# Soft MoE, then top-2 MoE: other rooms for rows and weights, halved weights made in the front, late zero pieces, products of zeros in waits

### What does this kernel compute?

```python
x = conv(x, softmax(weight))            # 7 causal taps, one set per head; 14336 rows of 192
logits = x @ phi                        # 32 slots, 4 per expert
slot_input = softmax(logits, 0).T @ x
slot_out[e] = relu(slot_input[e] @ w1[e]) @ w2[e]          # 8 experts, F = 1024
x = softmax(logits, 1) @ slot_out       # the rows that the second MoE sees
noisy = x @ w_gate + log1p(exp(x @ w_noise)) * noise
top2, weights = two best experts of 8 of each row, softmax of their logits
out = sum over the two of weights * (relu(x @ t_w1[e]) @ t_w2[e])
```

### What does the change do?

The convolved rows lie in `stage1` and `gate_room` and no longer in the tile of the halved weights, so all eight halved matrices can be made inside the 14 steps. All sixteen slot weight matrices have other rooms and another order of loads. Nine of the fifteen zero pieces are issued behind the first-layer weights of the second MoE. The first three groups of transposes (`quads`) move from ahead of the last pair of experts to behind it. TensorE gets products of zeros that nobody reads (`keep_clock`, 384 columns each) in seven places of the program. Cut to its core:

```diff
-    MAX_AT = {0: 0, 1: 1, 2: 2, 4: 3, 8: 4, 9: 5, 10: 6, 11: 7}
-    HIGH_AT = {2: (0,), 4: (1,), 5: (2,), 6: (3,), 12: (4,), 13: (5,), 14: (6, 7)}
-    LOW_AT = {3: (0,), 5: (1,), 6: (2,), 7: (3,), 13: (4,), 14: (5, 6, 7)}
+    MAX_AT = {0: 0, 1: 1, 2: 2, 3: 3, 6: 4, 7: 5, 8: 6, 9: 7}
+    HIGH_AT = {2: (0,), 3: (1,), 4: (2,), 5: (3,), 8: (4,), 9: (5,), 10: (6,), 11: (7,)}
+    LOW_AT = {3: (0,), 4: (1,), 5: (2,), 6: (3,), 9: (4,), 10: (5,), 11: (6,), 12: (7,)}
...
-        xc = w2hl[:, 0:E // 2, :, :].rearrange("p e j d -> p (e j d)").bitcast(F32).rearrange(
-            "p (a t d) -> p a t d", a=2, t=CH)
-        noise_raw = a3_f[0:T, 2 * FJ * D:2 * FJ * D + P * E]
+        xc = [room.rearrange("p (t d) -> p t d", t=CH)
+              for room in (stage1[:, 0:CH * D], gate_room[:, 2 * ST * P:2 * ST * P + CH * D])]
+        noise_raw = stage1[0:T, CH * D:CH * D + P * E]
...
-        w1_rooms = [r1, r2, x1, x2, gr2, cv1, gr1, r1]
-        w1_again_rooms = [r1, stage2[:, 0:2 * F], a3_f[:, 0:2 * F], a3_f[:, 2 * F:4 * F], r2, x1, cv1, x2]
+        x0, x1, x2 = ring[:, 0:2 * F], ring[:, 4 * F:6 * F], ring[:, 2 * F:4 * F]
+        g1, g2 = gate_room[:, 0:2 * F], gate_room[:, 2 * F:4 * F]
+        b1, b2 = a3_f[:, 0:2 * F], a3_f[:, 2 * F:4 * F]
+        s1, cv1 = stage2[:, 0:2 * F], cv_room[:, 0:2 * F]
+        w1_rooms = [x1, s1, x2, x0, cv1, g2, b1, b2]
+        w1_again_rooms = [b1, b2, r1, s1, cv1, r2, x1, x2]
-        w2_rooms = t2_rooms + [r2[:, 0:W2N], x1[:, 2 * F - W2N:2 * F], gr2[:, 0:W2N], cv1[:, 0:W2N]]
+        w2_rooms = [stage2[:, 2 * F:2 * F + W2N], g1[:, 0:W2N], stage1[:, 0:W2N], stage1[:, W2N:2 * W2N],
+                    x1[:, 2 * F - W2N:2 * F], s1[:, 0:W2N], g2[:, 0:W2N], cv1[:, 0:W2N]]
@@ sync (the queue of loads) @@
-            load_w1(0)
-            load_w1(1)
-            load_w1(4)
...
-            for k in range(6, T // 8 + 1):
-                zero_out(k)
             sp.wait_ge(cv_ps, 8 * (NSB - 1))
+            load_w1(0)
+            sp.wait_ge(w2_lo, 6)
+            load_w1(1)
+            load_w2(0)
+            sp.wait_ge(cv_ps, 8 * NSB)
             load_w1(2)
-            sp.wait_ge(cv_ps, 8 * NSB)
             load_w1(3)
+            load_w1(4)
+            sp.wait_ge(w2_lo, 8)
+            load_w1(6)
+            load_w1(7)
+            sp.wait_ge(g_ps, STEPS - 2)
             load_w1(5)
             sp.wait_ge(lg_ps, STEPS)
-            load_w1(6)
-            for e in range(3):
-                sp.wait_ge(w2_lo, 5 + e)
-                load_w2(e)
+            load_w2(1)
+            sp.wait_ge(g_ps, STEPS)
+            load_w2(2)
+            load_w2(3)
             sp.wait_ge(w1s_used, 2)
-            load_w1(7)
             load_w2(4)
-            sp.wait_ge(w2_lo, 8)
-            load_w2(3)
-            sp.wait_ge(w1s_used, 4)
             load_w2(5)
...
                 sp.dma_start(w1_again(e), t_w1_v[e]).then_inc(w1_in[e], 16)
+            for k in range(6, T // 8 + 1):
+                zero_out(k)
@@ vector, behind the merge @@
-            low_half(5)
             c_sum(STEPS - 2)
             c_sum(STEPS - 1)
-            low_half(6)
-            low_half(7)
...
-            for q in range(QUADS_H):
-                turned_c(q)
+            turned_c(0)
@@ tensor @@
             for e in range(0, E, 2):
-                if e == E - 2:
-                    for q in range(QUADS_H):
-                        quads(q)
-                    pe.wait_ge(hilo_ready, 1)
...
-            quads(QUADS_H)
+            quads(0)
...
-            quads(QUADS_H + 1)
-            for e in range(E):
-                if 0 < e <= QGROUPS - QUADS_H - 2:
-                    quads(QUADS_H + 1 + e)
+            quads(1)
+            pe.wait_ge(hilo_ready, 1)
...
+            for n, e in enumerate(range(E)):
+                if 0 < n <= QGROUPS - 2:
+                    quads(n + 1)
...
+            def keep_clock(n, bank):
+
+                for _ in range(n):
+                    t_.matmul(ps[:, bank, 0:2 * D], zero16[:, 0:P], zero16[:, 0:2 * D], start=True, stop=True,
+                              skip_group_check=True)
+            keep_clock(3, 1)
             pe.wait_ge(sor_ready, 1)
...
+            keep_clock(3, 1)
             pe.wait_ge(so_ready, 4)
...
+            keep_clock(4, 1)
             pe.wait_ge(gbd_ready, 1)
...
                 mm.then_inc(gl_ps, 1)
+                keep_clock(2, 1)
...
+            keep_clock(10, 4)
             pe.wait_ge(part_max, E + 1)
             t_.matmul(ps[:, 5, 0:P], sc(SC_L1M).to_broadcast([P, P]), ident[:, :], start=True, stop=True).then_inc(max_ps, 1)
+            keep_clock(14, 4)
             pe.wait_ge(gl_late, 2)
...
             pe.nop().then_inc(tab_ps, 1)
+            keep_clock(34, 1)
```

More of the change, by code:

```diff
@@ L70, in soft_then_top2_moe @@
     QGROUPS = T // 16
-    QUADS_H = 3
     GATE_PARTS = ((0, 3 * 16), (3 * 16, T))
@@ L201, in soft_then_top2_moe @@
         cut = [3 * 4 * P]
+        so_rows = carve(D)
+        cut = [2 * F]
         h_t = carve(FJ * E * (NS + SL)).rearrange("p (j x) -> p j x", j=FJ)
-        so_rows = carve(D)
-        cut = [4 * F]
-        h_rows = carve(BANK)
+        h_rows = stage1[:, 2 * FJ * D:2 * FJ * D + BANK]
         a_halves = cT_room.bitcast(F16).rearrange("p (i k f) -> p i k f", i=E // 2, k=2)
@@ L252, in cT @@
             return cT4[:, q, :] if q < 3 else (wins if q < 5 else halo)[:, (q + 1) % 2 * 4 * P:((q + 1) % 2 + 1) * 4 * P]
+        W2N = FJ * D
         r1, r2 = stage1[:, 0:2 * F], stage1[:, 2 * F:4 * F]
[L255 to L258, removed]
-        w1_rooms = [r1, r2, x1, x2, gr2, cv1, gr1, r1]
-        w1_again_rooms = [r1, stage2[:, 0:2 * F], a3_f[:, 0:2 * F], a3_f[:, 2 * F:4 * F], r2, x1, cv1, x2]
-        W2N = FJ * D
+        x0, x1, x2 = ring[:, 0:2 * F], ring[:, 4 * F:6 * F], ring[:, 2 * F:4 * F]
+        g1, g2 = gate_room[:, 0:2 * F], gate_room[:, 2 * F:4 * F]
+        b1, b2 = a3_f[:, 0:2 * F], a3_f[:, 2 * F:4 * F]
+        s1, cv1 = stage2[:, 0:2 * F], cv_room[:, 0:2 * F]
+        dense = [cv_room[:, 2 * F:2 * F + 4 * P], stage1[:, 4 * F - 4 * P:4 * F]]
+        w1_rooms = [x1, s1, x2, x0, cv1, g2, b1, b2]
+        w1_again_rooms = [b1, b2, r1, s1, cv1, r2, x1, x2]
         t2_rooms = [stage2[:, 0:W2N], stage2[:, W2N:2 * W2N], a3_f[:, 0:W2N], a3_f[:, W2N:2 * W2N]]
-        w2_rooms = t2_rooms + [r2[:, 0:W2N], x1[:, 2 * F - W2N:2 * F], gr2[:, 0:W2N], cv1[:, 0:W2N]]
+        w2_rooms = [stage2[:, 2 * F:2 * F + W2N], g1[:, 0:W2N], stage1[:, 0:W2N], stage1[:, W2N:2 * W2N],
+                    x1[:, 2 * F - W2N:2 * F], s1[:, 0:W2N], g2[:, 0:W2N], cv1[:, 0:W2N]]
         def w1s(e):
@@ L471, in _ @@
             load_t2(4)
+            load_t2(5)
             for k in range(3, 6):
@@ L475, in _ @@
             load_tail(5)
-            load_t2(5)
             load_t2(6)
+            load_t2(7)
             load_x(6)
             load_tail(6)
-            load_t2(7)
-            for k in range(6, T // 8 + 1):
-                zero_out(k)
             sp.wait_ge(cv_ps, 8 * (NSB - 1))
+            load_w1(0)
[3 more added lines that the diff above has]
+            sp.wait_ge(cv_ps, 8 * NSB)
             load_w1(2)
-            sp.wait_ge(cv_ps, 8 * NSB)
             load_w1(3)
+            load_w1(4)
[3 more added lines that the diff above has]
+            sp.wait_ge(g_ps, STEPS - 2)
             load_w1(5)
             sp.wait_ge(lg_ps, STEPS)
-            load_w1(6)
-            for e in range(3):
-                sp.wait_ge(w2_lo, 5 + e)
-                load_w2(e)
+            load_w2(1)
+            sp.wait_ge(g_ps, STEPS)
+            load_w2(2)
+            load_w2(3)
             sp.wait_ge(w1s_used, 2)
-            load_w1(7)
             load_w2(4)
-            sp.wait_ge(w2_lo, 8)
-            load_w2(3)
-            sp.wait_ge(w1s_used, 4)
             load_w2(5)
@@ L505, in _ @@
                     sp.wait_ge(w1s_used, E)
-                elif e == 1:
-                    sp.wait_ge(so_ps, 2)
                 elif e == 2:
                     sp.wait_ge(so_ps, 4)
+                elif e == 3:
+                    sp.wait_ge(so_ps, 6)
                 elif e == 4:
[L511 to L514, removed]
                     sp.wait_ge(so_ps, E)
-                elif e == 7:
-                    sp.wait_ge(sot_ps, 1)
                 sp.dma_start(w1_again(e), t_w1_v[e]).then_inc(w1_in[e], 16)
+            for k in range(6, T // 8 + 1):
+                zero_out(k)
             sp.wait_ge(a_lo, E // 2)
@@ L696, in conv_out @@
                 act.wait_ge(cv_ps, 4 * r + g + 1)
-                a.activation(xc[:, r // 2 % 2, :, h * GRP:(h + 1) * GRP],
+                a.activation(xc[r // 2 % 2][:, :, h * GRP:(h + 1) * GRP],
                              ps[:, cv_bank(r, g), 0:COLS].rearrange("p (t d) -> p t d", d=GRP), ACT.Copy,
@@ L735, in high_half @@
                 act.wait_ge(s2_ready, k + 1)
-                if k >= 4:
-                    act.wait_ge(g_ps, STEPS - 2 if e >= 2 else STEPS)
```

(33 more changed lines are left out.)

### What did one profiled run look like?

The page is one execution under the profiler, slowest core; times in us unless marked ns, Lnnn a source line. Parts: engine busy times, 40 slices in busy tenths (PEclk is TensorE's granted clock), DMA queues, the critical chain, the costliest instruction groups (busy, mean ns, idle before and its releaser), DMA issues. The chain is left out here.

```text
span 843.3 us, 25471 instructions
## 1 busy us (share of the span) xinstructions
PE 790.8 (94%) x7467; PEld 583.1 (69%) x7468; DVE 637.3 (76%) x1628; ACT 480.8 (57%) x1060; POOL 354.7 (42%) x396
## 2 busy tenths in 40 slices
PE   4999987867969999999999999999999999999994
PEld 3555552734447888777777777777777777777773
DVE  6787776598958888877777777777777777777772
ACT  2566565133635555556666666666666666666662
POOL 7000001001033333345666666666666566666642
PEclk9999997765879999999999999999999999999998
DMA  9999969945022333334444445444444444444441
GB/s 246 271 293 327 336 187 257 279 120 160 11 72 80 88 98 84 92 106 116 108 114 108 112 108 117 109 110 111 112 107 114 116 108 112 107 116 105 118 110 19
DMA packets 98723, 115.21 MB, mean 137 GB/s; under 512 B 13088, under 2 KB 71824, under 8 KB 98544
## 3 DMA queue, kind: packets, MB, share of 16 engines
q1 hardware_dynamic: 80512, 97.59, 40.8%
q0 software_dynamic: 17536, 16.91, 12.1%
q10 hardware_dynamic: 624, 0.04, 0.0%
HBM read 39.74 MB, written 27.77 MB: 80 GB/s over the span
## 5 line engine op out<-in xcount | busy, mean ns | idle before, releaser
L1785 PE MATMUL ps<-w2hl,x_ring 128*128 x1848 | 339.3, 326 | 0.0
L841 ACT ACTIVATE x_ring<-ps 128x512 f16<-128x512 f32 x462 | 250.7, 595 | 107.8 <-PE ps L1764 104.9
L1386 DVE SCALAR_TENSOR_TENSOR x_ring<-ps,x_ring 128x512 f16<-128x512 f32 x462 | 297.2, 685 | 17.5 <-ACT x_ring L841 13.7
L637 POOL DMA_INDIRECT stage<-pay_rows,row_id x146 | 142.6, 976 | 247.1 <-PE ps L1764 189.5
L1785 PEld LDWEIGHTS ps<-w2hl,x_ring 128*128 128x128 f16 x1848 | 171.0, 98 | 90.9 <-issue 1.0
L651 POOL DMA_INDIRECT out_rows<-x_ring,row_out x146 | 182.5, 1250 | 58.3 <-issue 42.5
L1789 PE MATMUL ps<-w2hl,x_ring 128*128 x1848 | 190.6, 246 | 1.0 <-DVE x_ring L1386 1.0
L1789 PEld LDWEIGHTS ps<-w2hl,x_ring 128*128 128x128 f16 x1848 | 159.7, 98 | 31.5 <-DVE x_ring L1386 1.6
L1764 PE MATMUL ps<-c,x_ring 96*128 96x128 f16 x1848 | 142.4, 220 | 0.5 <-DVE c L1379 0.5
L847 ACT ACTIVATE x_ring<-ps,scl 128x192 f32<-128x192 f32 x146 | 61.4, 420 | 116.0 <-PE ps L1789 116.0
L1764 PEld LDWEIGHTS ps<-c,x_ring 96*128 96x128 f16 x1848 | 120.6, 98 | 0.9 <-issue 0.7
(11 more groups left out here) (352 smaller groups left out, 704.3 us busy)
## 6 DMA issues: line engine op xcount, KB each, us to landing
x_ring<-a_room SPq DMA_DIRECT2D x231, 192.0 KB
out_rows<-zero SPq DMA_DIRECT2D x14, 768.0 KB, 8.4
stage<-in_moe_w SPq DMA_DIRECT2D x13, 768.0 KB, 8.0
x_ring<-in_x SPq DMA_DIRECT2D x6, 1536.0 KB, 11.7
a_room<-in_moe_w SPq DMA_DIRECT2D x8, 768.0 KB, 9.3
x_ring<-in_moe_w SPq DMA_DIRECT2D x5, 768.0 KB, 12.7
stage<-pay_rows,row_id POOLq DMA_INDIRECT x146, 2.8
out_rows<-x_ring,row_out POOLq DMA_INDIRECT x146, 2.3
```

The costliest lines, as they stand in the source:

```text
L637: g.indirect_dma_start(crow[:, n % CR, :], None, pay[:, :], bass.IndirectOffsetOnAxis(ap=row_id[:, n:n + 1], axis=0)).then_inc(g_in[n % CR ...
L841: a.activation(hh[:, m % 2, 4 * half:4 * half + 4, :].rearrange("p j q -> p (j q)"), ps[:, 2 + 2 * (m % 2) + half, :], ACT.Relu).then_inc( ...
L1386: last = v.scalar_tensor_tensor(hl[:, m % 2, 4 * half:4 * half + 4, :].rearrange("p j q -> p (j q)"), ps[:, 2 + 2 * (m % 2) + half, :], 0. ...
L1785: t_.matmul(ps[:, 6 + b % 2, 0:2 * D], hh[:, m % 2, j, :], w, start=k == 0 and j == 0, stop=False)
```

### What were the times without the change?

| what | before |
|---|---|
| time, median of 3 (lowest to highest) | 845.34 us (844.66 to 845.76) |
| time of the profiled execution | 845.18 us |
| its span | 843.3 us |
| mean granted TensorE clock | 0.953 |
| TensorE busy | 790.8 us (94%) |
| VectorE busy | 637.3 us (76%) |
| ScalarE busy | 480.8 us (57%) |
| GpSimd busy | 354.7 us (42%) |
| DMA, mean over the span | 137 GB/s |

### What did the forecast say?

The main loop is bound by TensorE and unchanged; the gain lies in the chain before it and the loop's first blocks. Sum: -7 - 3 - 2.5 - 3 + 2 = -13.5 us, so 832 us, range 824 to 841.

### What happened to the run time?

Run time went down by 0.52%.

| what | before | after |
|---|---|---|
| time, median of 18 runs each | 845.17 us | 840.90 us |
| lowest to highest | 842.01 to 846.21 | 836.49 to 843.96 |
| time of the profiled execution | 845.18 us | 842.58 us |
| its span | 843.3 us | 840.5 us |
| mean granted TensorE clock | 0.953 | 0.967 |

The ratio is 0.9948, 95% interval 0.9936 to 0.9961: 4.3 us faster, about a third of the 13.5 us that were forecast, and outside the range. The changed kernel's executions spread over 7.5 us, those of before over 4.2.

The account below looks back on a forecast made before the run.

Parts of the forecast that it names:

- Expert stretch: Slot experts before the gate logits: last pair follows at once, hidden rows about 9 us sooner, three transposed groups 2 back: 7 us.
- Fillers keep the clock at 2.4 GHz in the gate logits: Gate logits: fillers in the waits before and between keep full clock, so VectorE gets its input 3 us sooner.
- Ranking at full clock: Ranking after the gate logits, at half clock before: full clock saves 2.5 us, with VectorE in the chain.
- First blocks of the main loop: After the tables: first main blocks take 2.76 us where later ones take 1.46; 3 us to gain.
- Front: Three front steps with a maximum and a low half on VectorE each push the exponentials 0.8 us: 2 us lost.
- The strongest rival: Clock stays 1.2 GHz through fillers, front loses 5 us, late weights stall experts: about 850 us; slower given 0.07.

### Why was the prediction wrong?

It said faster, 832 us; the kernel took 840.9 us. The main cause: the early gain ran into the stream of weight loads, and into a half clock that the new fillers (products of zeros) did not lift; they only added their own time to it. The slot experts' hidden rows were ready 9.2 us sooner, but of that only 0.3 us was left when the ranking began, at the read of the largest row sum (185.72 us against 186.03). The runs show the two parts. With the fillers in the middle taken out and those behind the lookup kept, that read came at 182.73 us and the kernel took 838.3 us. With more fillers that held 2.4 GHz all through the gate logits, the selection came 5.7 us sooner, but TensorE waited 7.6 us more for the second MoE's first-layer matrices and the kernel took 839.8 us; only with 1.38 MB taken out of the loads on top of a held clock did it take 836.7 us. By the medians, the new rooms and loads without any fillers took 842.8 us, with only the 34 fillers behind the lookup 838.3 us, and with all fillers 840.9 us: of the 5 us that the prediction gave the rooms and loads (7 won, 2 lost in the front) about 2.4 came.

- **Expert stretch, 7 us shorter: measured 5.2** (from the first expert product to the last second-layer products 26.8 us before, 21.6 after; with the front's loss the latter came 4.4 us sooner). That the last pair of experts would follow at once, and the hidden rows come about 9 us sooner, was right. What failed is the step from there: I took the second-layer weights to be there in time. TensorE waited 0.72 and 2.33 us for those of experts 6 and 7, whose loads go into rooms that the experts ahead of them must first give back.
- **Fillers keep the clock at 2.4 GHz in the gate logits, 3 us sooner: this step failed, with the sign turned: of the 4.4 us sooner at its start 0.3 were left at the row sum.** From VectorE's copy of the slot outputs to the first group of gate logits it took 3.1 us before (157.28 to 160.36) and 4.1 us after (152.84 to 156.96), and 3.8 us with the fillers in the middle taken out, so 0.3 us of it is theirs and 0.7 us the half clock's; the groups went from 1.77 to 2.24 us apart, with those fillers out back to 1.79 (5.38 us for three). The clock fell to 1.2 GHz at 153 us, behind a stretch in which TensorE, waiting for the weights, was busy only 1.15 of 3 us, and stayed there to 173 us though TensorE was always busy. In the run with fillers in that wait too the clock stayed at 2.4 GHz until TensorE was done with the gate logits, and so it did where seven eighths of those weights were not loaded and TensorE did not wait for them; so it is the wait that the change had left open that let it fall. The Trainium skill, TensorE: Matmul & The Clock Gate, Part 1, says that "the default state is throttled, and activity releases the throttle". The clock held in these two runs agrees. The 20 us at 1.2 GHz in which the profile has TensorE busy throughout do not, if busy time in the profile (where the ends of products are modelled) counts as activity, and the measurement decides.
- **What the sum left out: the loads as the next limit.** With all loads kept, the last pair of the second MoE's first-layer matrices was in place at nearly the same time in every trace: 180.6 us before, by 179.9 us after, and at 178.3 to 180.4 us in the runs of the change that waited for it; with 1.38 MB less to load it was there at 176.1 us. The change moved nine zero pieces out of the front, but also three slot weight matrices (2.36 MB) from the front to behind 96 us, where they wait for room: from 100 to 112 us the DMA engines moved 141 GB/s, before the change 319. From 118 us on they are full. The eight first-layer matrices of the second MoE also came in more slowly: between 161 and 176 us the engines moved 221 to 232 GB/s, before the change 244 to 254. The zero pieces are not the reason: with them issued last of all it was no faster (209 to 221 GB/s in that stretch with the waits filled, 227 to 236 without) and with the waits filled TensorE waited as long for the matrices (5.25 and 2.03 us against 5.22 and 2.09). What slows them stays open.
- **Ranking at full clock, 2.5 us: measured 0.6** (from 0.3 to 0.9 us between the row sum and the lookup). The clock was 1.00 from 182 to 187 us, but 0.50 again by 197 us; fillers stand before the ranking, not in the waits inside it. They did not help it either: with the fillers in the middle taken out it took 21.3 us, with them 22.3, before the change 22.9.
- **First blocks of the main loop, 3 us: measured 1.9** (from 1.0 to 2.8 us sooner). The mechanism was right: 34 fillers fill the wait, and the first products take 1.47 us instead of 2.76. The size was off: only the first block had run at the half clock, and the next one took 1.46 us before the change already. At full clock TensorE also meets a second wait for VectorE (0.35 us, beside 0.47 us that was there before). Between kernels without any fillers and with these alone, the profile shows 2.0 us and the medians 4.5.
- **Front, 2 us lost: measured 0.8.** Of the three steps in which VectorE has both a maximum and a low half to make, two cost TensorE a wait, of 0.36 us each (at 49.76 and 97.57 us); the prediction gave each of the three 0.8 us.
- **The strongest rival**, about 850 us, had late weights making the experts wait, the fillers costing time at 1.2 GHz and the front losing 5 us. The first two happened, at about 3 us each, the front lost 0.8 us, and the gain was large enough to stay ahead.

The changed kernel's spread (836.5 to 844.0 us) fits this. In one execution of nearly the same program (nine zero pieces issued later, 838.0 us) the slot experts ran late at 1.2 GHz, TensorE then found the second-layer weights in place, and the clock held through the gate logits; in the profiled one of the change (842.6 us) TensorE came sooner, waited, and the clock fell. The mean granted clocks agree: of the change's 18 executions the five at 0.970 or less took 840.8 to 844.0 us, the thirteen at 0.973 or more 836.5 to 842.2. So the half clock in the gate logits is likely the course of the slower ones, and in the others the first-layer loads are the limit, as in that run (waits of 4.04 and 1.93 us). That this explains the whole spread is argued, not shown.

### What carries over to other kernels?

When a stage is pulled forward, ask what the next stages read and when those bytes land: add up the bytes of the load queue from the last point where it was idle to each consumer, and cap the gain there. Products of zeros paid where they fill one whole wait that ends in full work, as the 34 behind the lookup do (2.0 us in the profiled pair, 4.5 us by the medians); strewn behind a wait that stays open, they ran at the low clock here, where a pair took 0.64 us; in the run with late zero pieces, whose clock held, it took 0.32. Freeing the DMA engines while no room was free to load into brought nothing here.

### What did the runs show of the hardware?

- TensorE stayed at 1.2 GHz for 20 us while the profile had it busy without a break (153 to 173 us, gate logits of 64 columns with fillers between). With the same instructions entered at 2.4 GHz the clock stayed there until the last of them, in four runs (added fillers in the waits, with and without late zero pieces; late zero pieces alone; fewer second-layer bytes): here the state at the entry decided, not the stage.
- A higher mean clock did not mean a shorter time: 0.977 and 839.8 us with fillers in the waits, 0.969 and 838.3 us with only the last ones.
- The DMA engines were as full (share 1.10) at 326 to 332 GB/s while second-layer weights (rows of 768 bytes on 128 partitions) came in, as they were (share 1.01 to 1.05) at 209 to 254 GB/s while first-layer ones did (rows of 4 KB on 96 partitions). A full share did not tell the rate.
